# Attention masks added by TensorE, and value products over all 128 rows

## The edit

- The mask no longer goes through VectorE. TensorE writes it into each score bank first, as a bfloat16 product of the identity with the mask over all 128 rows (two products per unit, each for two heads), and the four score products add to it. The mask's constant is divided by the scale, since ScalarE now applies the scale within the exponential, reading the scores from the banks. VectorE takes the maximum straight from the banks and then scales that small result by a separate instruction. The tile `masked` is gone.
- The value products use all 128 rows for every unit: the value tiles of the class units, now held per unit, have zero rows below their 72, and the transposed probabilities are read over all rows.
- Three constant products (`spin`) run ahead of the first scores and seven ahead of the first attention step, beside the twelve at the start; the first also wait for the masks.
- A unit's scores now wait for the probabilities of the unit two before, where they waited for its masked scores.

```diff
 SCALE = DH ** -0.5
-NEG = -1e9
+NEG = -1e9 / SCALE
...
         ident_r = c("ident_r", [P, P], FP32R)
-        mask_first = c("mask_first", [P, P])
-        mask_local = c("mask_local", [P, P])
-        mask_stride = c("mask_stride", [P, P])
+        ident_b = c("ident_b", [P, P], BF16)
+        mask_first = c("mask_first", [P, P], BF16)
+        mask_local = c("mask_local", [P, P], BF16)
+        mask_stride = c("mask_stride", [P, P], BF16)
         gates = c("gates", [P, KD, 2 * E])
...
         ids_now = c("ids_now", [P, 2, 1], U32)
+        raw_max = c("raw_max", [P, 2, HL])
         neg_max = c("neg_max", [P, 2, HL])
...
         qk_in = a("qk_in", [QT, QKB, 2, HL * DH])
-        v_in = a("v_in", [P, VB, HL, DV])
+        v_local = a("v_local", [P, TILES, HL, DV])
+        v_class = a("v_class", [P, CLASSES, HL, DV])
         x_g = a("x_g", [P, 2 * MTT, D])
         xg_t = a("xg_t", [P, 2, 2, KD, MT], FP32R)
         a = Region(RING1, STAGE)
         lg_t = a("lg_t", [4 * E, N])
-        w = Region(WORK, END)
-        masked = w("masked", [P, 2, HL, P])
+        w = Region(WORK + 3 * HL * P * 4, END)
         probs = w("probs", [P, 2, HL, P])
...
+        def v_rows(j):
+            return v_local[:, j, :, :] if j < TILES else v_class[:, j - TILES, :, :]
...
             for w in range(QKB):
+                if w == TILES:
+                    sp.wait_ge(v_zero, 1)
                 load_qk(ONE(0), w, w, wait=False)
...
             act.wait_ge(cst, 1)
+            act.activation(ident_b[:, :], ident[:, :], ACT.Copy).then_inc(ident_b_ready, 1)
             act.activation(ident_r[:, :], ident[:, :], ACT.Copy).then_inc(cst_act, 1)
...
                 for ch in range(HL):
-                    last = act.activation(probs[0:nq, j % 2, ch, 0:nk], masked[0:nq, j % 2, ch, 0:nk], ACT.Exp,
-                                          bias=neg_max[0:nq, j % 2, ch:ch + 1])
+                    at = ch % 2 * 2 * P
+                    last = act.activation(probs[0:nq, j % 2, ch, 0:nk],
+                                          ps[0:nq, 2 + 2 * (j % 2) + ch // 2, at:at + nk], ACT.Exp,
+                                          bias=neg_max[0:nq, j % 2, ch:ch + 1], scale=SCALE)
                 last.then_inc(probs_ready, 1)
...
                .then_inc(class_mask, 1)
-            dve.memset(v_in[:, :, :, DH:DV], 1.0).then_inc(v_ones, 1)
+            dve.memset(v_class[P // 2:P, :, :, :], 0.0).then_inc(v_zero, 1)
+            dve.memset(v_local[:, :, :, DH:DV], 1.0).then_inc(v_ones, 1)
+            dve.wait_ge(v_zero, 1)
+            dve.memset(v_class[0:CT, :, :, DH:DV], 1.0).then_inc(v_ones, 1)
             dve.memset(one8[:, :], 1.0).then_inc(cst_dve, 1)
...
-            def mask_max(j, n):
-                _, _, nq, nk, mask = unit(j)
+            def row_max(j, n):
+                _, _, nq, nk, _ = unit(j)
+                r = j % 2
                 dve.wait_ge(scores_ready, n + 1)
                 if not (isinstance(n, int) and n < 2):
                     dve.wait_ge(probs_ready, n - 1)
-                r = j % 2
                 src = ps[0:nq, 2 + 2 * r:4 + 2 * r, :].rearrange("p b (c n) -> p (b c) n", c=2)[:, :, 0:nk]
-                dve.scalar_tensor_tensor(masked[0:nq, j % 2, :, 0:nk], src, SCALE,
-                                         mask[0:nq, 0:nk].unsqueeze(1).to_broadcast([nq, HL, nk]),
-                                         ALU.mult, ALU.add).then_inc(scores_masked, 1)
-                dve.wait_ge(scores_masked, n + 1)
-                dve.tensor_reduce(neg_max[0:nq, j % 2, :], masked[0:nq, j % 2, :, 0:nk], AX.X, ALU.max,
-                                  negate=True).then_inc(max_ready, 1)
+                dve.tensor_reduce(raw_max[0:nq, r, :], src, AX.X, ALU.max, negate=True).then_inc(raw_max_ready, 1)
+                dve.wait_ge(raw_max_ready, n + 1)
+                dve.tensor_scalar(neg_max[0:nq, r, :], raw_max[0:nq, r, :], SCALE, None, ALU.mult)\
+                   .then_inc(max_ready, 1)
...
-            dve.wait_ge(cst, 4)
-            mask_max(0, 0)
-            mask_max(1, 1)
+            row_max(0, 0)
+            row_max(1, 1)
             attn_step(0, 0)
...
+            def spin(times):
+                for _ in range(times):
+                    mm_(ps[:, 7, :].rearrange("p (c n) -> p c n", c=4), ones[:, :],
+                        ones[:, :].unsqueeze(1).to_broadcast([P, 4, P]), start=True, stop=True)
...
             def scores(j, n):
-                local, t, nq, nk, _ = unit(j)
+                local, t, nq, nk, mask = unit(j)
                 pe.wait_ge(qkT_copied, n + (2 if local and t == 0 else 1))
                 if not (isinstance(n, int) and n < 2):
-                    pe.wait_ge(scores_masked, n - 1)
+                    pe.wait_ge(probs_ready, n - 1)
+                for half in range(2):
+                    both = ps[0:nq, 2 + 2 * (j % 2) + half, :].rearrange("p (c n) -> p c n", c=2)[:, :, 0:nk]
+                    mm_(both, ident_b[:, 0:nq], mask[:, 0:nk].unsqueeze(1).to_broadcast([P, 2, nk]),
+                        start=True, stop=False)
                 for ch in range(HL):
...
                     last = mm_(ps[0:nq, 2 + 2 * (j % 2) + half, pair * 2 * P:pair * 2 * P + nk], qs, ks,
-                               start=True, stop=True)
+                               start=False, stop=pair == 1)
                 last.then_inc(scores_ready, 1)
...
                 _, _, nq, nk, _ = unit(j)
-                pe.wait_ge(v_loaded[j % VB], b_off * (16 * UNITS // VB) + (j // VB + 1) * 16)
+                pe.wait_ge(v_loaded[j], b_off * 16 + 16)
                 pe.wait_ge(probsT_copied, n + 1)
                 pe.wait_ge(attn_copied, n)
                 for ch in range(HL):
                     head = ch % 2 * 2 + ch // 2
-                    last = mm_(ps[0:nq, 7, head * DV:(head + 1) * DV], probs_t[0:nk, j % 2, ch, 0:nq],
-                               v_in[0:nk, j % VB, head, :], start=True, stop=True)
+                    last = mm_(ps[0:nq, 7, head * DV:(head + 1) * DV], probs_t[:, j % 2, ch, 0:nq],
+                               v_rows(j)[:, head, :], start=True, stop=True)
                 last.then_inc(attn_ready, 1)
...
             pe.wait_ge(cst_dve, 1)
-            for _ in range(WARM):
-                mm_(ps[:, 7, :].rearrange("p (c n) -> p c n", c=4), ones[:, :],
-                    ones[:, :].unsqueeze(1).to_broadcast([P, 4, P]), start=True, stop=True)
+            spin(WARM)
             pe.wait_ge(cst, 1)
             for w in range(2):
                 transpose_qk(0, w, w, first=True)
+            pe.wait_ge(ident_b_ready, 1)
+            pe.wait_ge(cst, 3)
+            spin(3)
             scores(0, 0)
             transpose_qk(0, 2, 2)
             scores(1, 1)
             transpose_qk(0, 3, 3)
-            pe.wait_ge(v_ones, 1)
+            pe.wait_ge(v_ones, 2)
+            pe.wait_ge(cst, 4)
+            spin(7)
             for n in range(2):
```

More of the change, by code:

```diff
@@ L233, in build @@
         qk_loaded = [sem(f"qk_loaded{i}") for i in range(QKB)]
-        v_loaded = [sem(f"v_loaded{i}") for i in range(VB)]
+        v_loaded = [sem(f"v_loaded{i}") for i in range(UNITS)]
+        v_zero = sem("v_zero")
         v_ones = sem("v_ones")
@@ L241, in build @@
         scores_ready = sem("scores_ready")
-        scores_masked = sem("scores_masked")
+        ident_b_ready = sem("ident_b_ready")
+        raw_max_ready = sem("raw_max_ready")
         max_ready = sem("max_ready")
@@ L364, in load_v @@
                     sp.wait_ge(attn_ready, n - VB + 1)
-                sp.dma_start(v_in[0:nk, j % VB, :, 0:DH], rows).then_inc(v_loaded[j % VB], 16)
+                sp.dma_start(v_rows(j)[0:nk, :, 0:DH], rows).then_inc(v_loaded[j], 16)
             def chunk(place, src, before=None):
@@ L894, in attn_step @@
                 if more:
-                    mask_max((j + 2) % UNITS, n + 2)
+                    row_max((j + 2) % UNITS, n + 2)
                 copy_probsT(j, n)
@@ L1310, in _ @@
             pe.wait_ge(qkT_copied, NU)
-            pe.wait_ge(scores_masked, NU)
+            pe.wait_ge(probs_ready, NU)
             transpose_x(0, 0)
```

## What the kernel has to compute

```python
# q, k, v: (4, 8, 576, 64)
scores = scale * np.matmul(q, k.transpose(0, 1, 3, 2))
rel = pos[:, None] - pos[None, :]
mask_local = (rel >= 0) & (rel < 32)                                     # heads 0 to 3
mask_strided = (rel >= 0) & (pos[None, :] % 32 == pos[:, None] % 32)     # heads 4 to 7
scores = np.where(masks[None, :, :, :], scores, -1000000000.0)
scores = scores - np.max(scores, axis=-1, keepdims=True)
attn = np.exp(scores)
attn = attn / (np.sum(attn, axis=-1, keepdims=True) + 1e-09)
x = np.matmul(attn, v)
# then: top-1 of 8 experts, 512 -> 1024 -> 512 with relu, times two gates
# then: rms norm, silu(x @ w_gate) * (x @ w_val) @ w_out, 512 -> 1536 -> 512
```

## Where the time went without the edit

| | before |
|---|---|
| median of 3 runs | 1048.5 us (1041.68 to 1051.5) |
| the profiled execution, its own time | 1048.96 us |
| span of its trace | 1047.1 us |
| granted TensorE clock, mean over the span | 0.889 |
| busy: TensorE products / weight loads | 94% / 83% |
| busy: VectorE / ScalarE / GpSimd | 46% / 32% / 21% |

### Its profile

One profiled execution on the slowest core, in us unless ns is written; L12 is line 12 of the kernel. 1 busy time (PEld: TensorE's weight loads), 2 busy tenths in 40 slices (PEclk: granted clock), 3 DMA queues, 4 the chain that ended last, 5 costly groups with the idle time before them and its releaser, 6 DMA issues.

```text
span 1047.1 us, 16772 instructions
## 1 busy us (share of the span) xinstructions
PE 985.2 (94%) x5462; PEld 865.5 (83%) x5463; DVE 482.6 (46%) x812; ACT 334.3 (32%) x766; POOL 224.7 (21%) x237
## 2 busy tenths in 40 slices
PE   8999999736999999999994899999999999999998
PEld 6888987524888888888783799999999999999997
DVE  5676768569064265662601553333333333333323
ACT  4444444312444444444442311211211211211111
POOL 1111111106465455664622100000000000000000
PEclk7555555677999999999997899999999999999999
DMA  6434447507353353551601300000000000000000
GB/s 151 121 98 113 108 101 231 167 20 278 124 200 108 134 200 121 212 198 62 225 24 50 111 11 22 31 11 21 30 10 20 30 10 20 30 0 0 31 1 30
DMA packets 94402, 90.70 MB, mean 87 GB/s; under 512 B 65088, under 2 KB 65536, under 8 KB 94368
## 3 DMA queue, kind: packets, MB, share of 16 engines
q1 hardware_dynamic: 84640, 67.68, 20.8%
q0 software_dynamic: 6128, 16.01, 4.9%
q10 hardware_dynamic: 3600, 6.57, 1.6%
HBM read 74.23 MB, written 16.00 MB: 86 GB/s over the span
## 4 chain that ended last, share of the span: by engine, by line
PE 66%; issue 18%; POOL 10%; DVE 4%; ACT 1%; DMA 1%; POOLq 0%; ACTq 0%; DVEq 0%
PE ps L1462 29%; PE ps L1480 14%; PE ps L1240 5%; POOL h_t L548 5%; PE ps L1218 4%; POOL x_in L532 3%; PE ps L1228 3%; PE ps L1198 3%; PE ps L1385 3%; PE ps L1369 2%; POOL ids_now L528 1%; PE ps L1294 1%; PE ps L1439 1%; DVE xg_t L921 1%; DMA x_rows<-x_out 1%
## 5 line engine op out<-in xcount | busy, mean ns | idle before, releaser
L1462 PE MATMUL ps<-n_t,arena 128*128 (+1 forms) x1728 | 314.6, 337 | 1.4 <-DVE n_t L1123 1.4
L1462 PEld LDWEIGHTS ps<-n_t,arena 128*128 128x128 f32 x1728 | 304.9, 189 | 8.2 <-DVE n_t L1123 1.8
L1480 PE MATMUL ps<-arena,u_split 128*128 128x512 f32 x648 | 164.1, 398 | 0.9 <-DVE u_split L1136 0.9
L1385 PE MATMUL ps<-arena,h_t 128*128 x600 | 147.0, 399 | 4.3 <-POOL h_t L548 4.3
L1369 PE MATMUL ps<-arena,x_t 128*128 x600 | 144.1, 396 | 6.7 <-POOL x_t L539 3.6
L952 DVE CAST arena<-stage 128x2048 fp32r<-128x2048 f32 x39 | 63.1, 1619 | 174.6 <-PE ps L1385 170.9
L1480 PEld LDWEIGHTS ps<-arena,u_split 128*128 128x128 f32 x648 | 119.8, 188 | 24.1 <-ACT u_split L800 1.3
L1385 PEld LDWEIGHTS ps<-arena,h_t 128*128 128x128 f32 x600 | 111.7, 190 | 30.2 <-issue 7.8
L1369 PEld LDWEIGHTS ps<-arena,x_t 128*128 128x128 f32 x600 | 111.9, 190 | 29.5 <-issue 7.3
L1129 DVE TENSOR_TENSOR act_u<-act_u,ps 128x384 f32<-128x384 f32 x72 | 39.8, 553 | 184.3 <-ACT act_u L789 184.3
L548 POOL TENSOR_TENSOR h_t<-h_raw_t,h_t 128x512 fp32r<-128x512 f32 x50 | 88.4, 1771 | 127.9 <-ACT h_raw_t L725 127.5
(11 more groups left out here) (154 smaller groups left out, 915.1 us busy)
## 6 DMA issues: line engine op xcount, KB each, us to landing
stage<-in_moe_w_dram SPq DMA_DIRECT2D x30, 1024.0 KB, 5.2
y_slots<-y_out ACTq DMA_DIRECT2D x25, 256.5 KB, 2.8
x_g<-x_rows SPq DMA_DIRECT2D x18, 256.0 KB, 3.1
out_dram<-o_buf SPq DMA_DIRECT2D x18, 256.0 KB, 2.0
v_in<-in_v_dram SPq DMA_DIRECT2D x24, 128.0 KB
stage<-in_moe_w_gate_dram SPq DMA_DIRECT2D x3, 1024.0 KB, 5.4
stage<-in_moe_w_val_dram SPq DMA_DIRECT2D x3, 1024.0 KB, 5.6
stage<-in_moe_w_out_dram SPq DMA_DIRECT2D x3, 1024.0 KB, 5.4
```

The source lines that it names most:

```text
L1385: last = mm_(ps[:, 6, :], h_t[:, pa, cc, :], arena[:, bass.ds(off + col, 512)], start=cc == 0 and n == 0, stop=cc == KF - 1 and n == 2)
L1462: last = mm_(ps[:, 2 * n + j % 2, 0:MT], arena[:, col:col + P], rows, start=cc == 0 and i == 0, stop=cc == KD - 1 and i == 2)
L1480: last = mm_(ps[:, 4 + t, :], u_split[:, j % 2, pa, t * P:(t + 1) * P], arena[:, at + pb * CH:at + pb * CH + 512], start=j == 0 and i == 0 ...
```

## Measured

The edit saved 4.6% of the run time.

| | before | after |
|---|---|---|
| median | 1047.45 us (1041.68 to 1051.5, 4 runs) | 998.8 us (996.69 to 1001.14, 4 runs) |
| ratio | | 0.954 (95% interval 0.949 to 0.959) |
| the profiled execution, its own time / span | 1048.96 / 1047.1 us | 999.07 / 997.2 us |
| granted TensorE clock, mean over the span | 0.889 | 0.959 |

A forecast was written before the change was run, and what follows sets the result against it. TensorE was taken to bound attention at half clock: its 185 us become 108 at full clock, plus 11 for masks and 18 for waits make 137, saving 48 us. Forecast 1000 us, range 984 to 1064.

The forecast's parts named there:

- TensorE bounds attention at half clock: In attention, some 185 us, TensorE is the bound: busy 39.42 of 40 us at a granted clock of 0.50.
- busy share alone does not explain the clock; rows may: Full-row routing ran at 1.00, busy 2.86 of 4 us; attention at 0.50, busy 39.42 of 40; full rows likely hold 1.00.
- constant products in the first waits are part of it: Clock fell near 11 us, TensorE waiting for first units; constant products fill those waits, helping hold 1.00 for most of attention.
- The sum's 108 us for TensorE plus 11 for masks, 119: In attention, TensorE's 185 us become 108 at full clock; mask products add about 11, making 119.
- The sum's 18 us for "waits between engines": In attention, TensorE and VectorE come close, so waits between engines, estimated at 18 us, make it 137 us.
- VectorE was put at 106 us with 8 for the new small instruction: VectorE's attention work: 129 us, less 31 for masks, plus about 8 for the new small operation, gives 106.
- Later stages keep their time: Stages after attention are not touched by the change and keep their time.
- The strongest rival, the clock at 0.50 and 1068 us: Attention's clock stays at or returns to 0.50; 20 us of added products stand: 1068 us; slower by over 1% given 0.21.
- The 0.37 us for 512 columns: Price per constant product, from 12 taking 4.4 us; used for mask products: 0.21 us a class unit, 0.37 a local one.

## Looking back

### Why the prediction was right, and where its steps missed

The main cause of the measured gain (1047.45 to 998.8 us, ratio 0.954) is the TensorE clock in attention: 0.50 before, 1.00 after for all but the tail. It comes from the rows that the products feed. With the class values over 128 instead of 72 rows, their tiles held one per unit and nothing else changed, the kernel took 1004.7 us where the one before took 1040.87 on the same chip. With every product of the change, but class values and masks over 72 or 96 rows, it took 1040.81 us (three runs at 1030.13 to 1054.62, one at 999.04). How the rows act on the clock no run shows.

- Step "TensorE bounds attention at half clock": held. It was busy 88.84 of 90 us, a unit (four heads of one block of queries) each 3.21 us; at full clock a unit takes 2.09 us and TensorE is still the bound, 86.34 of 90 us.
- Step "busy share alone does not explain the clock; rows may": held, by the two kernels above. The Trainium skill, "TensorE: Matmul & The Clock Gate", section "What's actually happening", has the gate follow how busy the array has recently been. Read as the busy share of a profile, this case disagrees: the clock was 0.50 at 88.84 of 90 us and 1.00 at 77.58 of 90.
- Step "constant products in the first waits are part of it": missed. Without them the changed kernel took 998.17 us; the clock fell near 14 us and was back near 21 us. With them alone the kernel before took 1040.17 us, ratio 0.998: its clock held through the first units, and fell near 34 us. Either of the two full-row changes sufficed in most runs: with the masks on TensorE over all rows and the class values over 72, 1005.86 us, with one run of four at 1055.0; with the class values over all rows and the masks on VectorE, 1007.19 us.
- The sum's 108 us for TensorE plus 11 for masks, 119: near. 56 units at 2.09 us are 117 us; masks take 0.22 us of a local unit and 0.13 us of a class unit, 9 us for 24 and 32.
- The sum's 18 us for "waits between engines", with no row behind it: the size came out by luck, the reason was wrong. Attention took 133 us from 8 to 141 us, 16 above those 117. TensorE was idle just 3.66 of 90 us in the steady stretch. The rest is the tail. Four of its units also carry the splitting of the first expert weights on VectorE and take 3.52 us each, VectorE busy 6.72 of 7 us, which makes some 6 us; such a unit takes as long at half and at full clock (3.80 and 3.81 us with the mask on VectorE). And VectorE waits for two stores of results while weights are loaded (the stores take 4.5 us from 111.5 and 6.2 us from 131.0); after the first the clock goes to 0.50, to stay there to about 145 us. The forecast had full clock to the end of attention and no term for either. No run took the waits away, so what they cost was not tested.
- VectorE was put at 106 us with 8 for the new small instruction. It measured 75.83 us for 43 units, which makes 99 for 56, and 9.4 us for the instruction. VectorE would have been the bound without the mask's move: 2.31 us a unit with the mask on it (VectorE busy 81.52 of 90 us, TensorE 77.59), 2.09 without. So at full clock the move gains some 0.2 us a unit, where at half clock it costs 0.33.
- "Later stages keep their time": held within 0.5 us (routing began 50.4 us earlier, the span is 49.9 shorter).
- The strongest rival, the clock at 0.50 and 1068 us: its price was 16 us for the masks' products and 4 for the constant ones. At half clock the same 14 units took 49.83 us with the masks and 45.14 without, which makes 19 us for 56 units. The 0.37 us for 512 columns that the price rests on was no half-clock figure: those constant products lie in a stretch recorded at 1.00, and seven of them later took 1.68 us at 1.00, 0.24 us each. That the sum came within 3 us is luck. Runs of the changed kernel with fewer rows that had mean clocks of 0.894 to 0.897 took 1051 to 1055 us, on a chip where the kernel before took 1041 to 1043 in the median; none of them was profiled, so where they lost the clock, and why they stay short of 1068, is open. The rival's reason was true as far as it went: local units had full-row values and ran at half clock before. They are 6 of 14 units; it took full rows in the class units' values, or in the masks, as well.

### What to carry to other kernels

When TensorE bounds a stage at a granted clock of 0.50 though it is busy all the time, look at how many of the 128 rows its products feed: rows added to a short contraction, with zeros in one operand, took no time here (145 ns a weight load and 228 ns a product, with 72 rows and with 128) and were worth 36 us of 1041. Judge such a change over several runs and by the clock of each, since a kernel near the edge holds the clock in one run and loses it in the next. Price the engine that comes next at full clock before stopping: with the mask still on VectorE, it was busy 81.5 of 90 us and TensorE 77.6.

### What was not expected of the hardware

- A lost clock and a held one can be two lasting states of the same work. With the products of the change over fewer rows, one run in four took 999.04 us at a mean clock of 0.959, as the changed kernel does. The profiled one, of 1030.13 us, lost the clock where TensorE was idle for 1.00 of 4 us, and had 0.50 for the 100 us and more of attention left, with TensorE busy 69.42 of 70.
- The changed kernel without its ten added constant products got a lost clock back in the midst of attention, with only the local units' masks added so far: 0.50 at 18 to 20 us, 1.00 at 22 to 24 us.
- Two kernels with the same products up to 27.6 us differed in the first waits: the kernel before fell to 0.50 where TensorE was busy 0.98 of 2 us, the one with full-row class values, which had none yet, stayed at 1.00 with 0.87 of 2. What decides there is open.
- The Trainium skill, "TensorE: Matmul & The Clock Gate", section "LDWEIGHTS (loading the stationary operand)", says that a weight load's time goes by its columns, not by its rows. The trace agrees: 145 ns median for 72 and for 128 rows of 72 columns.
- ScalarE's exponentials became shorter when they read the scores from the banks (and applied the scale): 314 ns a class head and 362 a local one, where they took 342 and 388 from VectorE's masked scores.
